# Reordering ScalarE's and VectorE's work in the first tile of layer 1

### What is the reference?

```python
def _attn_ref(q, k, v, alpha):           # B, H, S, D = 4, 8, 768, 48
    state = np.zeros((B, H, D, D), dtype=np.float32)
    for t in range(S):
        state = alpha[:, :, t, :, None] * state + np.einsum('bhd,bhe->bhde', k[:, :, t], v[:, :, t])
        y[:, :, t] = np.einsum('bhd,bhde->bhe', q[:, :, t], state)
    return y

def _moe_ref(x, w_in, w_out):            # 3072 tokens, d_model 384, d_ff 2048
    h = x @ w_in
    g = np.where(h >= 1, h, np.where(h <= -1, 0.0, (h + 1) ** 2 / 4))
    return g @ w_out

def _moe2_ref(x, w_in, w_out):
    h = x @ w_in
    return (h * np.cos(h)) @ w_out

# reference: attention, its heads side by side as x, then _moe_ref, then _moe2_ref
```

### Which lines change?

Three things are moved, and no operation is added or removed.

- In the steps of the first tile ScalarE does the guards and then the high half of g ahead of what `urgent` holds (the copies of keys and y). In later tiles the order stays.
- VectorE's `prep_x` of chunk 5 goes from ahead of the first gate into step 0, behind the low half of g. Its guards stay where they were.
- Before the first step, VectorE takes all low parts of x first, then the low half of weight block 1, and then the first decay of chunk 4's state.

```diff
--- before.py
+++ after.py
@@ -56,7 +56,7 @@
 SLOT_B = {s + 2: g for g, s in STARTS.items()}
 SLOT_C = {s + (3 if g <= EASY else 4): g for g, s in STARTS.items()}
 STEP_MASK = {s + 2: g for g, s in STARTS.items()}
-PREP_X = {s - (2 if g <= EASY + 1 else 3): g for g, s in STARTS.items() if g > FIRST + 1}
+PREP_X = {max(s - (2 if g <= EASY + 1 else 3), 0): g for g, s in STARTS.items() if g > FIRST}
 PREP_P = {s - (1 if g <= EASY + 1 else 2): g for g, s in STARTS.items() if g > FIRST}
 SPLIT_X = {s + 4: g // 2 for s, g in SLOT_C.items() if g % 2 == 1}
 
@@ -657,12 +657,17 @@
                     act_w_hi(act, s, m + EARLY_W)
                 if m >= STEPS - FT + 3:
                     act_w_hi(act, s, FT + m - (STEPS - FT + 3))
+                if later is not None and m < FT:
+                    later(act, m)
+                if m < FT:
+                    act_g_hi(act, s, m)
                 if urgent is not None:
                     urgent(act, m)
-                act_g_hi(act, s, m)
+                if m >= FT:
+                    act_g_hi(act, s, m)
                 if m in SPLIT_X:
                     act_x_hi(act, s, SPLIT_X[m])
-                if later is not None:
+                if later is not None and m >= FT:
                     later(act, m)
             act.activation(table_sb[:, 1:2], table_sb[:, 0:1], ACT.Sin)
             for m in range(STEPS, 2 * STEPS):
@@ -908,7 +913,7 @@
                 act_y(act, SLOT_C[m - 2])
 
         def act_later(act, m):
-            if m in PREP_X:
+            if m in PREP_X and PREP_X[m] > FIRST + 1:
                 act_guard(act, PREP_X[m], 0)
             if m in PREP_P:
                 if PREP_P[m] > FIRST + 1:
@@ -997,13 +1002,12 @@
             dve_state_decay(dve, FIRST - 1, 1)
             w_lo(dve, sem, 0)
             dve_prep_p(dve, FIRST)
-            dve_state_decay(dve, FIRST, 0)
             dve_x_lo(dve, sem, 0)
             dve_pick_lo(dve, 2)
+            dve_pick_lo(dve, 3)
             w_lo(dve, sem, 1)
-            dve_pick_lo(dve, 3)
+            dve_state_decay(dve, FIRST, 0)
             w_lo(dve, sem, 2)
-            dve_prep_x(dve, FIRST + 1)
             dve_mlp(dve, sem, dve_urgent, dve_later, dve_judge, dve_flag)
 
             def general(dve):
```

### What does the profiler show before the change?

The page is one execution under the profiler, slowest core; times in us unless marked ns, Lnnn a source line. Parts: engine busy times, 40 slices in busy tenths (PEclk is TensorE's granted clock), DMA queues, the critical chain, the costliest instruction groups (busy, mean ns, idle before and its releaser), DMA issues.

```text
span 887.5 us, 15988 instructions
## 1 busy us (share of the span) xinstructions
PE 871.4 (98%) x6496; PEld 712.6 (80%) x6496; DVE 608.2 (69%) x992; ACT 414.0 (47%) x737; POOL 0.8 (0%) x10
## 2 busy tenths in 40 slices
PE   8799999999999999999999999999999999999997
PEld 7678778888888888888888888888888888888886
DVE  8899887677777777855577856556565655556563
ACT  4645544344345344433455644444544544544543
POOL 0000000000000000000000000000000000000000
PEclk7999999999999999999999999999999999999999
DMA  8655233124233212301353401001001001000001
GB/s 232 190 156 161 86 118 121 42 76 145 58 104 113 77 55 64 117 1 36 130 176 105 160 1 72 37 0 72 36 1 72 36 1 72 36 0 1 36 1 38
DMA packets 32430, 67.31 MB, mean 76 GB/s; under 512 B 3296, under 2 KB 19040, under 8 KB 30816
## 3 DMA queue, kind: packets, MB, share of 16 engines
q1 hardware_dynamic: 32080, 66.18, 23.0%
q10 hardware_dynamic: 272, 0.05, 0.0%
HBM read 47.74 MB, written 18.48 MB: 75 GB/s over the span
## 4 chain that ended last, share of the span: by engine, by line
PE 89%; DVE 7%; issue 2%; ACT 2%; DMA 0%; SPq 0%; ACTq 0%; DVEq 0%
PE ps L540 41%; PE ps L503 41%; PE ps L346 2%; PE ps L435 1%; PE ps L387 1%; PE ps L420 1%; DVE w_hl L495 1%; DVE h_sb L554 1%; DVE dec_sb L295 1%; DVE g_hl L570 1%; DVE kx_sb L304 1%; DVE am_sb L360 1%; DVE dec_sb L308 1%; DVE g_sb L559 0%; DMA raw_sb<-raw 0%
## 5 line engine op out<-in xcount | busy, mean ns | idle before, releaser
L503 PE MATMUL ps<-x_hl,w_hl 128*128 128x512 f32 x1728 | 424.1, 390 | 6.4 <-ACT a_sb L550 4.9
L540 PE MATMUL ps<-g_hl,w_hl 128*128 128x512 f32 x1728 | 428.2, 392 | 0.0
L503 PEld LDWEIGHTS ps<-x_hl,w_hl 128*128 128x128 f32 x1728 | 323.7, 188 | 76.7 <-issue 4.2
L540 PEld LDWEIGHTS ps<-g_hl,w_hl 128*128 128x128 f32 x1728 | 321.2, 188 | 70.1
L566 ACT ACTIVATE g_hl<-g_sb 128x512 fp32r<-128x512 f32 x192 | 120.6, 628 | 145.7 <-DVE g_sb L559 141.4
L570 DVE TENSOR_TENSOR g_hl<-g_sb,g_hl 128x512 fp32r<-128x512 f32 x192 | 132.0, 687 | 63.6 <-ACT g_hl L566 63.6
L583 DVE TENSOR_SCALAR a_sb<-h_sb 128x512 f32<-128x512 f32 x96 | 41.0, 427 | 140.0 <-ACT h_sb L577 140.0
L577 ACT ACTIVATE h_sb<-ps,bias 128x512 f32<-128x512 f32 x96 | 66.1, 688 | 120.5 <-PE ps L503 120.5
L591 ACT ACTIVATE h_sb<-a_sb 128x512 f32<-128x512 f32 x96 | 60.7, 633 | 66.3 <-DVE a_sb L586 66.3
L550 ACT ACTIVATE a_sb<-ps,bias 128x512 f32<-128x512 f32 x96 | 65.7, 684 | 41.2 <-PE ps L503 40.7
L554 DVE SCALAR_TENSOR_TENSOR h_sb<-a_sb 128x512 f32<-128x512 f32 x96 | 65.9, 687 | 20.4 <-ACT a_sb L550 20.3
(11 more groups left out here) (70 smaller groups left out, 302.9 us busy)
## 6 DMA issues: line engine op xcount, KB each, us to landing
w_raw<-w SPq DMA_DIRECT2D x32, 384.0 KB, 3.3
raw_sb<-raw SPq DMA_DIRECT2D x22, 448.0 KB, 4.7
x_dram<-o_hl SPq DMA_DIRECT2D x6, 1536.0 KB, 5.2
x_hl<-x_dram SPq DMA_DIRECT2D x6, 1536.0 KB, 6.8
raw_sb<-raw SPq DMA_DIRECT2D x22, 228.4 KB, 3.4
v_sb<-v_in SPq DMA_DIRECT2D x24, 192.0 KB, 3.1
out<-o_hl SPq DMA_DIRECT2D x18, 256.0 KB, 2.1
x_dram<-y_sb SPq DMA_DIRECT2D x44, 96.0 KB, 2.1
```

What stands on the lines that cost most here:

```text
L503: mm = pe.matmul(ps[:, bank, :], w_hl[:, j, a, k * P:(k + 1) * P], x_hl[:, slot, c, k, :], start=k == 0 and i == 0, stop=k == KT - 1 and i ...
L540: mm = pe.matmul(ps[:, O_BANK + k, :], w_hl[:, j, a, DM + k * P:DM + (k + 1) * P], g_hl[:, m % 3, c, :], start=j == 0 and i == 0, stop=j = ...
```

### How long did it take before?

| what | value |
|---|---|
| time, median of 3 runs | 889.64 us (889.34 to 889.67) |
| the profiled execution's own time | 889.36 us |
| its span | 887.5 us |
| PE busy | 871.4 us, 98% |
| DVE busy | 608.2 us, 69% |
| ACT busy | 414.0 us, 47% |
| granted TensorE clock, mean | 0.992 of full speed |

### What was expected?

It took VectorE's chain of waits to pace the first tile, with TensorE's slack limiting gains. The start's 0.7 us plus 3.7 us from five steps gave 4.4 us, nearly all on the path: 885.2 us, range 883.6 to 887.0.

### What happened to the run time?

New time over old: 0.9937, so faster.

The kernel went from 889.65 us to 884.21 us, medians of four runs each (889.34 to 890.2 before, 883.26 to 885.01 after). The ratio is 0.9937, 95% interval 0.9921 to 0.9953: 5.4 us, with an interval from 4.2 to 7.0 us. The two profiled executions differ by less, 889.36 to 884.71 us (spans 887.5 and 882.8 us). The runs of after scatter by 1.8 us, those of before by 0.9 us. The pair of traces is what can be followed step by step, and it holds 4.7 us; the other 0.8 us of the medians is within the interval and isn't explained.

The account below looks back on a forecast made before the run.

Parts of the forecast that it names:

- What paced the first tile: From about 34 to 123 us VectorE's chain paces; a microsecond cut comes off the end while TensorE has slack.
- The start: Before the first gate: first hidden product ends about 1.5 us earlier, second gate only about 0.7 us earlier.
- The waits for the high half of g: Every third step, five times, g's low half waits 0.79 us on VectorE for its high half; the wait goes.
- The price of each: Gains of the five steps, limited by TensorE's slack: 0.6, 0.7, 1.2, 0.7 and 0.5 us, in all 3.7 us.
- the second one in both: Second of the five priced waits for g's high half in the first tile: estimated gain 0.7 us.
- Two causes inside ScalarE's order: High half comes during the mask; ScalarE reaches the next ramp about 1.1 us earlier; together priced at 3.7 us.
- Chunk 5's move: Its 2.0 us of preparation go between first and second gate, not saved; about 0.7 us idle before the first gate.
- The way it might have ended slower: Chunk 5's keys or a late load hold ScalarE's queue; TensorE idles longer in first steps: 892 us; slower, chance 0.03.

### Why was the prediction right, and where its terms were off?

The main cause of the outcome is ScalarE's order in the first tile: with it alone the kernel took 886.46 us beside 890.23 us for the kernel before. Inside the first tile, counted from the start of hidden product 0 to that of hidden product 17 (hidden product n is TensorE's nine matmuls of line 503 in step n), that order alone took off 3.74 us, of 4.35 us for the whole change. With VectorE's new start alone it was 0.52 us, and the time (890.4 us) could not be told from that of the kernel before. The prediction had 3.7 and 0.7 us for the two, 4.4 us in all, and so 885.2 us; measured were 884.21 us.

**What paced the first tile.** The prediction said that VectorE's chain paces the first tile and that what is cut from it comes off the end. Of the chain of waits between 34.6 and 123 us, some 53 us were on VectorE, 13 on ScalarE and 7 on TensorE before. And the cut came off the end: the lead at hidden product 17 was 4.32 us, and at the last products, some 750 us later, 4.44 us; no wait of TensorE shows in between. After the change, TensorE paces the tile: it has some 77 us of the same stretch of the chain.

**The start.** It was put at 0.7 us, read at the second gate, since 0.7 us of idle would open before the first gate. The steps came as said: the first hidden product ended 1.5 us earlier (36.95 us, before 38.48), an idle of 0.70 us opened, and the second gate stood at 45.05 instead of 45.82 us. The number is near the 0.52 us that the start is worth alone. But the second gate was not the only place to read: hidden product 3 came 1.60 us earlier in the full change, because before it was TensorE that was late there, not VectorE. It had waited 2.33 us for ramp 1 in front of hidden product 2. Ramp 1 stands in ScalarE's queue behind the keys' copy, and that copy waits for the mask. It still does after the change, but the mask comes 2.5 us earlier (39.11 us, before 41.59) and the high half of g is done during it, so TensorE waits 0.87 us. The prediction left out that wait altogether. The rows before, of ScalarE and then of TensorE:

```profile
42.31 0.49 ACT L370 ACTIVATE kt_sb<-ps 128x384 f32<-128x384 f32 x1 [2.31 <-DVE am_sb L360]
42.70 0.62 ACT L566 ACTIVATE g_hl<-g_sb 128x512 fp32r<-128x512 f32 x1
43.22 0.68 ACT L550 ACTIVATE a_sb<-ps,bias 128x512 f32<-128x512 f32 x1
```

```profile
39.41 2.31 PE L503 MATMUL ps<-x_hl,w_hl 128*128 128x512 f32 x9
44.04 2.33 PE L503 MATMUL ps<-x_hl,w_hl 128*128 128x512 f32 x9 [2.33 <-ACT a_sb L550]
```

With the start alone the lead at hidden product 3 was 1.32 us, and 0.8 us of that was lost again two products later, where TensorE's wait for a ramp grew from 0.59 to 1.29 us: that lead of TensorE was worth nothing while VectorE, which feeds it, kept its pace.

**The waits for the high half of g.** That they go away with the high half ahead of the copies was right: the waits of VectorE for it fell from 5.7 us to 0.7 us in the first tile. The prediction read five waits of 0.79 us; four were that long, and the one in step 15 was 1.66 us:

```profile
121.58 0.69 DVE L570 TENSOR_TENSOR g_hl<-g_sb,g_hl 128x512 fp32r<-128x512 f32 x1 [1.66 <-ACT g_hl L566]
```

The price of each was taken as 0.6, 0.7, 1.2, 0.7 and 0.5 us, limited by TensorE's slack. With ScalarE's order alone the leads gained in front of hidden products 5, 8, 11, 14 and 17 were 0.75, 0.07, 1.22, 0.54 and 0.61 us, in all 3.19 us instead of 3.7 us; another 0.55 us came up to hidden product 3, where the prediction counted nothing for this order. In the full change the five were 0.39, -0.02, 1.21, 0.53 and 0.61 us, behind a lead of 1.60 us at hidden product 3. The term that was mis-sized is the second one in both: it was to bring 0.7 us and brought nothing. TensorE went from product 5 to product 8 in 15.11 us before and in 15.13 us after: it was working without a wait in both, and the 0.79 us that VectorE saved there became a longer wait for chunk 6's states, 1.42 us instead of 0.56 us. So the sum, 4.4 us, is near the measured 4.35 us in part by luck: 0.7 us too much at the second wait, and some 0.6 us in the first steps that were left out.

**Two causes inside ScalarE's order.** The prediction named both, the high half and the guards, but gave them one price. With VectorE's start changed in all four, from hidden product 0 to 17:

| | guards behind the copies | guards ahead |
|---|---|---|
| high half of g behind the copies | 87.76 us | 85.41 us |
| high half of g ahead | 85.50 us | 83.93 us |

Each alone is worth 2.3 us (87.76 - 85.50 = 2.26, 87.76 - 85.41 = 2.35), both together 3.83 us. They work on two engines: the high half ends VectorE's waits, and the guards, 0.9 us each, leave the way of the next ramp, for which TensorE waits. In the timeline of ScalarE the ramp that follows the mask of step 3 came 2.90 us after the mask's start before (59.11 - 56.21) and 1.68 us after it with the change (57.12 - 55.44), that is 1.22 us sooner where the prediction said 1.1. That ramp before and then after:

```profile
59.11 0.68 ACT L550 ACTIVATE a_sb<-ps,bias 128x512 f32<-128x512 f32 x1
```

```profile
57.12 0.69 ACT L550 ACTIVATE a_sb<-ps,bias 128x512 f32<-128x512 f32 x1
```

The two overlap by 0.8 us (2.26 + 2.35 - 3.83). A part of this is TensorE's own work: from hidden product 3 to 17 it took 74.24 us with neither, and 70.25 us in the trace where it had no wait at all (ScalarE's order alone), so at most 4.0 us could be won there, while the two won 1.92 and 2.35 us there singly. Where the rest of the overlap comes from is not shown.

**Queues in order.** A ready ramp stood behind a copy that was not ready: before, ramp 1 ran at 43.22 us, though the matmuls that it reads had ended at 41.7 us (39.41 + 2.31), and the copy ahead of it waited for the mask until 42.3 us. The Trainium skill, "TensorE: Matmul & The Clock Gate", section "Architectural detail: the array is 16× 32×32, not 1× 128×128", says that ScalarE's and VectorE's queues are strictly first in, first out; these rows agree.

**Chunk 5's move.** The prediction called the move of chunk 5's first preparation (scan, reciprocal, product, keys) behind the first gate no saving, at the cost of 0.7 us of idle. With it put back ahead, the kernel took 885.64 and 885.35 us in two experiments, ratios to the kernel before of 0.9945 and 0.9941 with intervals that hold the change's 0.9937, so by time the move is worth nothing that can be told. In both traces TensorE then idled 2.08 us before hidden product 2, the granted clock fell to 0.50 of full speed there, 1.2 GHz, and that cost some 1.5 us; the stretch to hidden product 17 was 84.77 and 84.82 us, 0.84 and 0.89 us more than with the move. Without the fall it would be an estimated 83.3 us, less than the 83.93 us with the move: then the move would cost some 0.7 us and not save any. That stays open, as no run shows it at full clock.

**The way it might have ended slower** was a late load or late keys that hold ScalarE's queue, with the guards now ahead. It didn't come: no wait for a load stands in front of a guard in the first tile, and ScalarE still idles 2.18 us before the high half of step 3.

**The range** of 883.6 to 887.0 us held the time of 884.21 us. Between the two profiled executions there are 4.65 us (889.36 to 884.71 us), near the 4.4 us of the prediction; the medians differ by 5.44 us, and the 0.8 us between the two is not explained.

### What carries over to other kernels?

On an engine whose queue runs in order, put first what another engine waits for and what is ready, and put optional work (here a check of ranges) into the idle in front of a wait, not behind it. A cut wait is worth what the next engine can take up: read the start of the consumer's products, stretch by stretch, and compare the stretch with the consumer's own work without waits; where the two are equal already, the cut buys nothing there. A lead that one engine gains at the head of a pipeline can be lost within a few steps if another engine sets the pace: here 0.8 of 1.32 us went in two steps.

### What did the runs show of the hardware?

The granted clock fell to half early in the first tile in both profiled executions of the kernel that had chunk 5's preparation put back but all else changed, once as TensorE began again after an idle of 2.08 us and once some 1 us after that; it cost some 1.5 us in each. In the kernel before, an idle of 2.33 us at about the same place (41.7 to 44.04 us) passed at full clock. So the length of one idle doesn't tell whether the clock falls, and one trace doesn't tell what a kernel's usual clock is. The Trainium skill, "TensorE: Matmul & The Clock Gate", section "What's actually happening", says that the gate goes by how busy the engine has been lately and knows two speeds; that agrees with the 0.50 and 1.00 seen here, and what made the difference between these two kernels was not isolated.
